# Chunk of 448 tokens first, input sums kept in another buffer, gate and state loads issued earlier

## What was changed

1. `WIDTH` goes from (512, 512, 480, 512, ...) to (448, 512, 512, 512, ...). The half columns of the first chunk are 224 wide.
2. `snap` (3 tiles) and `hid` (2 tiles) become one buffer `spare`. In the two paired stages that come after a plain stage (3 and 5) the four sums of input tiles are written to `spare` instead of `gate`.
3. `load_chunk` is split into `load_gate` and `load_state`. In plain stages 2 and 4 the gate load stands at `g == 4` and waits for the scan of the chunk whose gate it overwrites; the state load stays at `g == 7`.
4. Start: the x load moves ahead of the second half of the gate load; `one_less_lb` moves from DVE to POOL, the first two `first_lo` too; on DVE all four reciprocals of a half stand together; ACT's order is changed accordingly.
5. Stage 4: two of the three `t_sum` operations, one `x_hi` and one `x_lo` move by one or two steps.
6. End: the last product (T4) of the last group goes ahead of the group's fourth tile; on DVE the last `evac` and `clip` go ahead of a `g_step`; the last remainder goes from POOL to DVE; the last store is two of half the size, each after its own half of the result.

```diff
-WIDTH = (512, 512, 480, 512, 512, 512, 512)
+WIDTH = (448, 512, 512, 512, 512, 512, 512)
...
 def by_dve(h):
-    return h % 4 == C12 or h % 4 == C11 and is_plain(stage_of(h))
+    return h % 4 == C12 or h % 4 == C11 and is_plain(stage_of(h)) or h == TILES_BEFORE[NS] - 1
...
+        spare = sbuf("spare", [P, 5 * 512], F32)
+        snap = [spare[:, k * 512:(k + 1) * 512] for k in range(3)]
+        hid = {C22: spare[:, 1536:2048], C21: spare[:, 2048:2560]}
...
         def sums_of(si):
-            return zout if STAGES[si][0] else gate
+            return zout if STAGES[si][0] else spare if is_plain(si - 1) else gate
...
+            def load_gate(c):
+                size = 4 * WIDTH[c]
+                if is_plain(2 * c - 4):
+                    sp.wait_ge(s_scan, part_n(c - 1, 3))
+                else:
+                    sp.wait_ge(s_xlo, input_n(2 * c - 3, 6))
+                sp.dma_start(gate[:, 0:size], ...).then_inc(s_gate, 16)
+
+            def load_state(c):
...
-                if si > 0 and si % 2 == 0 and si // 2 + 2 < CHUNKS and g == (7 if is_plain(si) else 6):
-                    load_chunk(si // 2 + 2)
+                if si > 0 and si % 2 == 0 and si // 2 + 2 < CHUNKS:
+                    if g == (4 if is_plain(si) else 6):
+                        load_gate(si // 2 + 2)
+                    if g == (7 if is_plain(si) else 6):
+                        load_state(si // 2 + 2)
...
+                if G == GROUPS - 1:
+                    last_product(si, g)
                 half_unit(fourth, 0)
...
@@ scalar, start
 blocks_hi(0, 0)
+f_step(0, 0)
+f_step(0, 1)
 exp_step(0, 2)
 inc_step(0, 2)
-f_step(0, 0)
+first_hi(0)
 exp_step(0, 3)
 inc_step(0, 3)
-f_step(0, 1)
+first_hi(1)
 blocks_hi(0, 1)
-first_hi(0)
-first_hi(1)
-down_hi(0, 0)
 for q in range(2, 4):
     f_step(0, q)
+down_hi(0, 0)
```

More of the change, by code:

```diff
@@ L132, in stored_n @@
 def stored_n(si):
-    return 16 * sum(1 if is_plain(s) else 2 for s in range(si + 1) if STAGES[s][0] == 1)
+    return 16 * sum(1 if is_plain(s) else 2 for s in range(si + 1) if STAGES[s][0] == 1) + 16 * (si == NS - 1)
 def is_made(G):
@@ L207, in build @@
         zout = sbuf("zout", [P, 4 * 512], F32)
-        hid = {i: sbuf(f"hid{i}", [P, 512], F32) for i in (C22, C21)}
-        snap = [sbuf(f"snap{k}", [P, 512], F32) for k in range(3)]
+        spare = sbuf("spare", [P, 5 * 512], F32)
+        snap = [spare[:, k * 512:(k + 1) * 512] for k in range(3)]
+        hid = {C22: spare[:, 1536:2048], C21: spare[:, 2048:2560]}
         g_act = [sbuf(f"g_act{i}", [P, 512], F32) for i in range(4)]
@@ L405, in store @@
                 for order, t in enumerate((0,) if is_plain(si) else (1, 0)):
+                    if si == NS - 1 and order == 1:
+                        for d in range(K):
+                            sp.wait_ge(s_z[d], evac_n(si, order))
+                            cols = slice((t * K + d) * n, (t * K + d + 1) * n)
+                            sp.dma_start(to[:, cols], zout[:, cols]).then_inc(s_store, 16)
+                        return
                     for d in range(K):
@@ L653, in _ @@
             end = TILES_BEFORE[NS]
-            unit(end - 5, 0)
-            last_product(NS - 1, NG - 1)
-            unit(end - 5, 1)
-            for h in range(end - 4, end):
+            for h in range(end - 5, end):
                 for d in range(K):
@@ L993, in _ @@
             end = TILES_BEFORE[NS]
+            act_step(end - 2)
             hi_step(end - 3)
-            act_step(end - 2)
             act_step(end - 1)
@@ L1096, in t_sum @@
                     dve.wait_ge(s_tsum, tsum_n(si, T1))
-                    dve.tensor_tensor(column(gate, 2, n), column(state, 3, n), column(gate, 0, n),
+                    dve.tensor_tensor(column(to, 2, n), column(state, 3, n), column(to, 0, n),
                                       ALU.subtract).then_inc(s_tsum, 1)
@@ L1100, in t_sum @@
                     dve.wait_ge(s_tsum, tsum_n(si, T2))
-                    dve.tensor_tensor(column(gate, 3, n), column(state, 1, n), column(gate, 2, n),
+                    dve.tensor_tensor(column(to, 3, n), column(state, 1, n), column(to, 2, n),
                                       ALU.subtract).then_inc(s_tsum, 1)
@@ L1288, in _ @@
             end = TILES_BEFORE[NS]
-            g_step(end - 3)
             evac(NS - 1, NG - 1, 2)
             clip(end - 1)
+            g_step(end - 3)
             g_step(end - 2)
@@ L1294, in _ @@
             g_step(end - 1)
+            lo_step(end - 1)
             z_evac(NS - 1, 0)
```

95 lines of the change are left out of this document (50 added, 45 removed).

## The computation

```python
sig = 1.0 / (1.0 + np.exp(-f_logit))
f = lower_bound + (1.0 - lower_bound) * sig
h = f[:, t] * h + (1.0 - f[:, t]) * x[:, t]      # for t in range(6080)
h1 = y @ w_in0;  z1 = (h1 * sigmoid(1.702 * h1)) @ w_out0
h2 = z1 @ w_in1
g = where(h2 >= 1, h2, where(h2 <= -1, 0, (h2 + 1) ** 2 / 4))
out = g @ w_out1
```

## Where the time went without the edit

| | us |
|---|---|
| three executions | 1046.55, 1050.33, 1045.23 |
| the profiled execution, its own time | 1046.1 |
| its span, first to last instruction | 1044.3 |
| PE busy | 1012.8 (97%) |
| DVE busy | 753.4 (72%) |
| ACT busy | 719.2 (69%) |
| POOL busy | 579.1 (55%) |
| DMA queue's packets | 35.4% of 16 engines' span |
| mean granted TensorE clock | 0.992 of full |

### Profiler output for the unedited kernel

How to read it: one execution, slowest core, us unless ns; L and a number is a source line. 1 busy time by engine, 2 the same in 40 slices (tenths; PEclk the granted TensorE clock), 3 DMA queues, 4 the chain that set the end, 5 groups by cost and what they waited for, 6 DMA issues and landing times.

```text
span 1044.3 us, 14215 instructions
## 1 busy us (share of the span) xinstructions
PE 1012.8 (97%) x4392; PEld 826.1 (79%) x4392; DVE 753.4 (72%) x1049; ACT 719.2 (69%) x1334; POOL 579.1 (55%) x473
## 2 busy tenths in 40 slices
PE   3999998999989999999999999999999999999998
PEld 3888887887768888888888888888888888888886
DVE  7977856877357888667789667889765456667665
ACT  5765757766466778677677777767766667777665
POOL 2556666847647547446737435745643754673433
PEclk9999999999989999999999999999999999999999
DMA  6564656433553232433223253323233223232411
GB/s 225 206 224 167 212 180 224 167 106 139 172 214 107 71 107 78 161 124 111 105 72 106 72 185 113 106 71 106 72 107 111 106 72 105 72 106 72 147 71 41
DMA packets 53036, 130.76 MB, mean 125 GB/s; under 512 B 5984, under 2 KB 16736, under 8 KB 51936
## 3 DMA queue, kind: packets, MB, share of 16 engines
q1 hardware_dynamic: 52960, 129.85, 35.4%
HBM read 106.82 MB, written 23.00 MB: 124 GB/s over the span
## 4 chain that ended last, share of the span: by engine, by line
PE 90%; DMA 3%; issue 2%; POOL 1%; DVE 1%; ACT 1%; SPq 1%; POOLq 0%; ACTq 0%; DVEq 0%
PE chain L477 24%; PE acc L519 16%; PE acc L518 16%; PE acc L515 16%; PE pair L477 12%; PE single L477 7%; DMA gate<-f_logit_dram 1%; DMA state<-x_dram 1%; POOL g_lo L1366 1%; DMA blocks_kept<-w_main 1%; DMA w_main<-blocks_kept 0%; ACT g_hi L798 0%; POOL xin0hi L1320 0%; DVE gate L1012 0%; DVE state L1041 0%
## 5 line engine op out<-in xcount | busy, mean ns | idle before, releaser
L1366 POOL TENSOR_TENSOR g_lo<-g_act,g_hi 128x512 fp32r<-128x512 f32 (+1 forms) x272 | 365.4, 1345 | 418.1 <-ACT g_hi L798 415.4
L758 ACT ACTIVATE snap<-chain 128x512 f32<-128x512 f32 (+1 forms) x240 | 141.8, 591 | 175.7 <-PE chain L477 175.1
L1127 DVE TENSOR_TENSOR hid<-pair,snap 128x512 f32<-128x512 f32 (+1 forms) x160 | 109.1, 682 | 156.1 <-PE pair L477 143.2
L798 ACT ACTIVATE g_hi<-g_act 128x512 fp32r<-128x512 f32 (+1 forms) x272 | 169.5, 623 | 11.0 <-DVE g_act L1151 9.2
L477 PE MATMUL chain<-xin1hi,w_main 128*128 128x512 f32 (+1 forms) x416 | 163.6, 397 | 7.2 <-ACT snap L758 7.2
L518 PE MATMUL acc<-g_lo,w_down1hi 128*128 128x512 f32 (+1 forms) x384 | 150.7, 392 | 1.1 <-POOL g_lo L1366 0.8
L515 PE MATMUL acc<-g_hi,w_down0hi 128*128 128x512 f32 (+1 forms) x384 | 150.4, 392 | 1.3 <-ACT g_hi L798 1.3
L519 PE MATMUL acc<-g_hi,w_down1lo 128*128 128x512 f32 (+1 forms) x384 | 150.7, 393 | 0.0
L515 PE MATMUL acc<-g_hi,w_down1hi 128*128 128x512 f32 (+1 forms) x384 | 150.7, 392 | 0.0
L518 PE MATMUL acc<-g_lo,w_down0hi 128*128 128x512 f32 (+1 forms) x384 | 150.2, 391 | 0.3 <-DVE g_lo L1162 0.3
L519 PE MATMUL acc<-g_hi,w_down0lo 128*128 128x512 f32 (+1 forms) x384 | 150.3, 391 | 0.0
(11 more groups left out here) (108 smaller groups left out, 2041.9 us busy)
## 6 DMA issues: line engine op xcount, KB each, us to landing
w_main<-sums_kept SPq DMA_DIRECT2D x80, 512.0 KB, 3.7
w_main<-blocks_kept SPq DMA_DIRECT2D x80, 256.0 KB, 2.9
w_a<-blocks_kept SPq DMA_DIRECT2D x80, 128.0 KB, 3.9
zout<-w_in_dram SPq DMA_DIRECT2D x32, 256.0 KB, 3.6
blocks_kept<-w_main SPq DMA_DIRECT2D x16, 512.0 KB, 3.3
w_main<-blocks_kept SPq DMA_DIRECT2D x16, 512.0 KB, 4.4
sums_kept<-xin0hi SPq DMA_DIRECT2D x16, 512.0 KB, 2.9
out_dram<-zout SPq DMA_DIRECT2D x10, 512.0 KB, 4.8
```

What stands on the lines that cost most here:

```text
L758: act.activation(snap[k][:, 0:n], chain[g % 2][:, 0:n], ACT.Copy).then_inc(s_snap, 1)
L798: act.activation(g_hi[h % 4][:, 0:n], activated(h), ACT.Copy).then_inc(s_ghi, 1)
L1127: dve.tensor_tensor(to[:, 0:n], bank[:, 0:n], snap[(0, 2, 1)[k]][:, 0:n], ALU.add).then_inc(s_evac, 1)
L1366: pool.tensor_tensor(g_lo[h % 4][:, 0:n], g_act[h % 4][:, 0:n], g_hi[h % 4][:, 0:n].bitcast(F32), ALU.subtract).then_inc(s_glo_pool, 1)
```

## Forecast, written ahead of the run

The prediction took PE, busy for 97% of the span, as the bound. Its terms, 4.0 + 6.4 + 3.5 + 1.2 - 1.0 = 14.1 us off 1046.1, gave 1032.0 us; own range 1029.5 to 1035, 8 in 10 1028.5 to 1037.

## Measured

Change in run time: -1.2%.

| | before | after |
|---|---|---|
| median of the executions, us | 1047.18 (4 runs, 1045.23 to 1050.33) | 1035.03 (4 runs, 1034.48 to 1035.79) |
| the profiled execution, its own time | 1046.1 | 1034.48 |
| its span | 1044.3 | 1032.7 |
| PE busy | 1012.8 (97%) | 1010.4 (98%) |
| mean granted TensorE clock | 0.992 | 0.996 |

The ratio of the times is 0.9882, with a 95% interval from 0.9856 to 0.9908: some 12 us faster. The median is 3.0 us above the forecast of 1032.0. It is level with the upper end of the forecast's own range (1029.5 to 1035) and inside the range given for 8 in 10 (1028.5 to 1037).

A forecast was written before the change was run, and what follows sets the result against it.

The forecast's parts named there:

- Starts of stages 3 and 5: Issuing the gate load earlier on SP removes both PE waits for `snap`: gain 4.0 and 6.4 us, low-clock stretches included.
- The beginning: Start of the kernel: first matmul and first unit come earlier, gain 3.5 us, bounds 0 and 3.9.
- Stages 0 and 1: Narrower stage 0: larger cover than in stage 2, so no loss counted; stage 1 had no term.
- Stage 2: Narrower tiles outpace fixed-size work, DVE and POOL's chain fall behind: 1.0 us lost, bounds 0 and 5.1.
- Widths: Stages 0 and 2 narrower, 9.4 us less; stages 3 and 6 wider, 9.4 us more: net 0.
- Stage 4: PE's 1.88 us wait for weights behind a weight-sum store that waited for POOL stays: 0.
- The end: Last product and last remainder come earlier, last store is halved: gain 1.2 us, bounds 0 and 1.7.
- the first rival: Beginning and stage 2 give less (late `w_out` block 1.0, scan meeting remainder 1.5, low clock 1.6): 1036 us, chance 0.22.
- Rival 2: Stage 4's wait shrinks and DVE keeps up in stage 2: 2.5 us more gained, 1029.5 us, chance 0.10.
- Rivals 3, 4 and 5: Early load doesn't help, 1042.4; narrow matmuls gain nothing, 1041.4; stage 2 at 1.2 GHz, 1064; chances 0.04, 0.02, 0.02.

The follow-up runs named there:

- The first experiment: The changed kernel with the gate load of plain stages back at the eighth group, spare buffer kept: 1045.51 us, ratio 1.0004.
- the second experiment: The changed kernel with the four sums in `gate` again at the old steps and the gate load at the seventh group: 1037.96 us, ratio 0.9939.
- the last experiment: The changed kernel, but POOL's first subtraction for the blocks of `w_out` waits for the four scans of chunk 0: 1034.9 us, ratio 0.9911.
- the last pair: The changed kernel with weight loads of stage 4's even groups ahead of the weight-sum stores: old widths 1027.73 us, ratio 0.9843; new widths 1030.72 us, ratio 0.9869.
- the fifth experiment: The changed kernel with stage 4's weight loads for groups 2, 4 and 6 issued on SP ahead of the weight-sum store: 1032.74 us, ratio 0.9874.
- the eighth: The changed kernel with the old order of the end, the two half-size last stores kept: 1034.19 us, ratio 0.9891.

## Looking back

### Why the prediction was right, and where it was off

It was right in direction, in mechanism and in its largest term, and 3.0 us too fast; by its own steps, against the profiled executions (14.1 us forecast, 11.6 measured):

- **Starts of stages 3 and 5**, forecast 4.0 and 6.4 us: 4.3 and 6.7. Both waits went, nothing was late next, and the 0.2 us that I had left at each place is all that remains. The first experiment shows that it is the place of the load. That the megabyte shares the DMA engines with no load that PE waits for was true of the fifth group only: the second experiment shows it false two groups later.
- **The beginning**, forecast 3.5 us: 2.6 at the end of stage 0. Each event came earlier than I had it: x landed at 6.93 us for 8, the first matmul was at 11.12 for 12.4, the first unit at 20.78 for 21.8. The term failed after that, at the idle time before the first unit. I had put the low-clock stretch behind it into a rival, and it came: nine matmuls at 373 ns in place of 203, 1.5 us. The third block of `w_out`, for which I had charged 0.4 us, landed at 17.81 us and ACT came at 17.96. The contention met the last scan and not the first remainders (0.69 and 0.66 us), which fell beside reciprocals as I had said, but for 0.2 us beside a scan. Of the eight reciprocals two ran alone (0.85 and 0.80 us) and six for the most part beside POOL (0.79 to 0.83). The rule of the Trainium skill (GPSIMD Engine Reference, Key points), that GpSimd's shared SBUF interfaces cost DVE on instructions with two SBUF inputs, agrees on both counts; the last experiment is its size here, 0.85 us for one meeting.
- **Stages 0 and 1**, not in the sum: 1.0 us lost in stage 1. "In stage 0 the cover is larger and I count nothing" is the sentence that failed, in two ways. In stage 0 itself PE did wait for remainders in most kernels with the new widths, for 1.01 us in the last pair; the profiled execution of the changed kernel is one without such a wait (see below). And behind stage 0 the cover that gave way was SP's: the second weight group of stage 1 is issued at 53.29 us, when a store of its blocks has landed (53.24), behind six other transfers, and PE, now earlier, was there at 58.7 while it landed at 59.40. With the old widths the stage loses nothing.
- **Stage 2**, forecast -1.0 us: -2.1. The mechanism was right, two waits of PE for remainders, each under 1 us, but the engine that was late is POOL, whose `g_lo` took 1.61 us beside DVE's operations where 1.15 is its usual time. I had worked the shortfall out for DVE and taken the near bound. With the old widths both waits are gone.
- **Widths**, forecast 0: 0.8 us gained in matmul time. The spacing falls by 28.2 ns for 64 columns, where I had 26. Together with what stages 0, 1 and 2 lose by them, the widths cost 3.0 us in the last pair. Net 0 was the right count of the matmuls and the wrong count of the change.
- **Stage 4**, forecast 0: -0.5. The wait stayed, 2.40 us for 1.88, with its low-clock stretch. The experiment with the order on SP confirms the cause that the prediction named, a load behind a store that waits for POOL.
- **The end**, forecast 1.2 us: 0.7. One PE wait of 0.81 us for POOL is left as said. It begins at the tile that I had it at, but the matmul starts 1.0 us behind PE's pace and not 0.7. The split between the terms was wrong: I had 1.1 us for the order and 0.1 for the halved store, and the experiment with the old order, which keeps the halved store, shows about 0.5 for the store and 0.2 for the order once the end of the last store counts.

Against the steps of the sum five things fell short by 4.0 us together (the beginning, stages 1, 2 and 4, the end), and two that came out better, the starts by 0.6 and the matmul time by 0.8, hid a part of that. It was also luck that the profiled execution had none of the waits of stage 0 that other kernels with these widths have.

The measured 1035.0 us is nearer to the 1036 of the first rival than to the forecast. Of its three mishaps the low-clock stretch came in full; a scan did meet POOL, at another operation than the remainder, for 0.85 us and not 1.5, and ACT did not wait for the block of `w_out`. Stage 2, in its title, lost more than forecast. Rival 2 did not come: stage 4's wait grew. Rivals 3, 4 and 5 are refuted: `take` waits only for PE's chain, the spacing fell with the columns (but for the first matmuls, see the last section), and in stage 2 the clock stayed at 1.00.

The stage-0 loss differs between kernels that are alike there (16.2 to 18.7 us with the beginning), more than the low-clock stretch explains. The rest lies in two places of PE's timeline. The first matmuls run at a wide spacing until some time between 14.9 and 17.7 us, which costs 1.8 to 3.4 us. And from 31 to 47 us PE waits in some kernels, mostly for remainders: in the fifth experiment (16.2) it lost 0.3 us by that, in the last pair's kernel with the new widths (18.7) 2.3. Where a low-clock stretch followed the first unit with the new widths (the changed kernel, the eighth and the last experiment), none of these waits came; PE is then some 1.6 us later at the same remainders. Why one execution has the stretch and another not stays open.

### What to carry to other kernels

Ask of a load that an engine waits for first where it stands in its queue and what holds the instructions ahead of it: here moving the issue of the gate loads was worth 11 us and that of the weight loads about 4 by PE's pace (1.4 to 4.2 by medians), and neither needed a faster transfer. Before narrowing a stage, list the work of fixed size beside it on every engine, the queue that issues DMAs included; PE gains its columns at once, and the waits that appear can cost more. Where two engines reach a point together, shortening one does nothing. What is gained at the end counts only up to the landing of the last store.

### What the runs showed of the hardware

- **Idle time and the clock.** Idle times of PE of about 1.4 to 2.5 us were sometimes followed by a stretch at half clock (21.88 to 25.29 us, for one) and sometimes not, at the same place in nearly the same kernel: at the first unit 1.43 us was (changed kernel), 1.42 and 1.51 were not, and 1.36 us with the old widths was in one kernel and was not in another; at stage 4's sixth group 1.88, 2.28 and 2.44 were, 2.24 and 2.47 were not. The three above 3 us (3.56, 3.99 and 4.58) were. One such stretch costs 1.6 us, eight matmuls at 427 ns in place of 232. Over 31 executions of the kernel before, the fastest (1042.3 to 1043.1 us) had a mean clock of 0.997 or 0.998, the slowest (1046.8 to 1048.7) of 0.992 to 0.995. A forecast to a microsecond has to carry this as a spread.
- **The first matmuls.** In the changed kernel the matmuls of 224 columns from 11.12 us on start 213 ns apart, and from 15.05 us on 112. In the kernel before, those of 256 columns from 15.90 us on also start 213 ns apart, and from 20.87 us on 118. Both times the trace's record of the clock begins at the moment of the change, so no row gives the clock ahead of it. Fewer columns bring nothing in that stretch.
- **The price of a meeting.** A scan of 224 columns takes 0.68 us alone and 1.53 beside one subtraction on POOL, a remainder 0.39 and 1.22. A `g_step` in the last stage took 1.78 us in place of 0.68 in the same way, beside a remainder of 512 columns on POOL that took 1.40 us and not 1.29. Over the changed kernel's trace two kinds of DVE operation are not slowed by POOL: reciprocals of 128 columns (median 942 ns alone, 945 with POOL busy for over half of the time), and `evac` with one input in PSUM (685 and 691 ns). A short overlap can be free too: the scan at 9.04 us ran for 0.23 us beside POOL and took 0.62.
- **Spacing.** Back to back the matmuls here start 231.8 ns apart at 512 columns. The Trainium skill (TensorE: Matmul & The Clock Gate, "Wait — 56ns, not 53.3ns?") gives columns over 2.4 GHz and about 2.5 ns, 215.7 ns at 512. The trace has 17 to 18.5 ns over the columns at 512, 480 and 448, and here the measurement decides.
